# Rebuilding the opening of an attention kernel: a second issuing queue for the constants, three bank pairs for the first maxima, the first statistics on VectorE

### What is the reference?

```python
q_bits = (np.einsum('bhsd,dk->bhsk', q, proj) > 0)      # 6 bits per row
k_bits = (np.einsum('bhsd,dk->bhsk', k, proj) > 0)
mask = q_bucket[:, :, :, None] == k_bucket[:, :, None, :]
scores = np.where(mask, scale * q @ k.T, -1e9)
attn = exp(scores - max); attn = attn / (sum + 1e-9)
x = attn @ v
x = prelu(x @ w_in, alpha) @ w_out
h = x @ w_in2; x = (P(h) / Q(h)) @ w_out2               # P of degree 3, Q of degree 2
```

### What was edited?

For the first head: `raw` is loaded in two halves; the projection comes ready laid out from the host and, with the columns of constants after the two matrices, is issued from ScalarE's queue. Four of the copies into `q1`, `k1` and `k2` and the two of the penalty rows are also issued there. The penalty rows of heads 0 and 1 are made half by GpSimd, half by ScalarE. The first head's maxima are taken over both halves in one reduction, from three pairs of banks in turn; VectorE makes the statistics; their rows are copied half by ScalarE, half by VectorE; the first two score products are issued ahead of the statistics. The bits of head 2 move ahead of the first head's loop. The warming products go from 12, 24, 2 and 14 to 5, 16, 2 and 4. For all heads, the sign of the maximum in the statistics is turned (`k2` has -1 in its rows), and GpSimd's chain there is one operation shorter.

```diff
-WARM = (12, 24, 2, 14)
+WARM = (5, 16, 2, 4)
@@ first head's loop, third step
-                            ([("bits", 2, 0)], []),
+                            ([], []),
@@ sync
-                sp.dma_start(raw[0][:], qk[0]).then_inc(s_raw[0], 16)
-                sp.wait_ge(s_pj0, 1)
-                (two transfers of proj into pj)
-                sp.dma_start(cst[:], consts).then_inc(s_cst, 16)
+                sp.dma_start(raw[0][:, 0:HALF], qk[0][:, 0:HALF]).then_inc(s_raw_left, 16)
+                sp.dma_start(raw[0][:, HALF:S], qk[0][:, HALF:S]).then_inc(s_raw[0], 16)
                 sp.dma_start(raw[1][:], qk[1]).then_inc(s_raw[1], 16)
+                sp.dma_start(cst[:, 0:C_S], consts[:, 0:C_S]).then_inc(s_cst, 16)
+                sp.dma_start(v_raw[0][:], v[0]).then_inc(s_vraw[0], 16)
...
                 fill_a(0, 0)
-                sp.wait_ge(s_ready, 1)
-                fill_b(0, 0)
+                (lo parts into k1[0] and q2[0])
                 load_raw(0, 1)
                 fill_a(1, 0)
+                sp.dma_start(v_raw[1][:], v[1]).then_inc(s_vraw[1], 16)
                 fill_b(1, 0)
                 load_raw(1, 1)
+                (alpha, a and b, which stood ahead of fill_a(0, 0))
                 fill_a(0, 1)
@@ tensor
+                def first_row_max():
+                    pe.wait_ge(s_a_in[0], 64)
+                    for c in range(KC):
+                        if c >= 3:
+                            pe.wait_ge(s_first_max, c - 2)
+                        elif c == 0:
+                            pe.wait_ge(s_a_free, 4)
+                        for i in range(2):
+                            m = pe.matmul(FIRST_BANKS[c % 3][:, i, 0:HALF], qa[0][0:BIT_ROW + 12, c * P:(c + 1) * P],
+                                          ka[0][0:BIT_ROW + 12, i * HALF:(i + 1) * HALF], start=True, stop=True)
+                        m.then_inc(s_first_out, 1)
+                        keep_warm(WARM[2])
...
-                pe.wait_ge(s_zero, 1)
+                pe.wait_ge(s_warm, 1)
                 keep_warm(WARM[0])
-                pe.wait_ge(s_pj, 16 * 2)
-                (bits 0, bits 1, warm, six chunks of head 0 through one bank pair, warm,
-                 turn, scores 0, scores 1, two chunks of head 1)
+                pe.wait_ge(s_pj, 16)
+                use("bits", 0, 0, 0, 0)
+                use("bits", 1, 0, 0, 2)
+                keep_warm(WARM[1])
+                first_row_max()
+                keep_warm(WARM[3])
+                pe.wait_ge(s_b_in[0], 128)
+                pe.wait_ge(s_first_max, KC - 1)
+                scores_one(0, 0)
+                scores_one(0, 1)
+                use("bits", 0, 1, 0, 4)
+                pe.wait_ge(s_cst, 16)
+                pe.wait_ge(s_id, 1)
+                first_turn()
+                use("a", 1, 0, 0, 6)
+                pe.wait_ge(s_ready, 1)
+                pe.wait_ge(s_stat, 16)
+                scores_two(0, 0)
+                scores_two(0, 1)
+                use("a", 1, 0, 1, 8)
@@ scalar
+                act.dma_start(pj[:], proj).then_inc(s_pj, 16)
+                act.dma_start(cst[:, C_S:C_ALL], consts[:, C_S:C_ALL]).then_inc(s_marks, 16)
                 split_qk(0, 0)
+                act.wait_ge(s_marks, 16)
+                first_bit_rows(0)
+                split_qk(1, 0)
+                first_fill_hi()
+                first_bit_rows(1)
                 act.wait_ge(s_cst, 16)
                 nc.scalar.activation(ident[:], cst[:, C_ID:C_ID + P], ACT.Copy).then_inc(s_id, 1)
-                split_qk(1, 0)
+                first_fill_pen()
                 act.wait_ge(s_ready, 1)
                 split_v(0, 0)
                 first_stat_rows()
...
@@ gpsimd
-                bit_rows(0, 0)
+                first_bit_rows(0)
                 split_qk(0, 0)
+                first_bit_rows(1)
+                v_partial(0, 0)
                 pool.wait_ge(s_ready, 1)
-                bit_rows(1, 0)
-                v_partial(0, 0)
                 split_v(0, 0)
                 split_qk(1, 0)
-                row_stats(0, 0)
+                bit_rows(0, 1)
+                v_partial(1, 0)
+                split_qk(0, 1)
@@ vector
+                def first_row_max():
+                    for c in range(KC):
+                        dve.wait_ge(s_first_out, c + 1)
+                        dve.tensor_reduce(top[:, c:c + 1], FIRST_BANKS[c % 3][:, :, 0:HALF], AX.XY,
+                                          ALU.max).then_inc(s_first_max, 1)
...
+                use("bits", 0, 0, 0, 0)
+                use("bits", 1, 0, 0, 2)
+                ones()
+                first_row_max()
+                first_row_stats()
+                use("bits", 0, 1, 0, 4)
+                dve.wait_ge(s_first_turned, 3)
+                dve.tensor_copy(q2[0][STAT_ROW:STAT_END, HALF:S], ps_o[STAT_ROW:STAT_END, 1, 0:HALF]).then_inc(s_stat, 8)
+                use("a", 1, 0, 0, 6)
+                first_sum_parts()
+                use("a", 1, 0, 1, 8)
                 low(0, 0)
```

More of the change, by code:

```diff
@@ L159, in build_program @@
             live = sb("live", [P, KC])
-            neg_max = sb("neg_max", [P, KC])
-            neg_live = sb("neg_live", [P, KC])
+            top_too = sb("top_too", [P, KC])
+            live_max = sb("live_max", [P, KC])
             mcols = [sb(f"mcols{u}", [P, STAT_ROW + STATS * KC], F32R) for u in range(2)]
@@ L175, in build_program @@
             s_ready = sem("s_ready")
-            s_pj0 = sem("s_pj0")
+            s_warm = sem("s_warm")
+            s_marks = sem("s_marks")
+            s_raw_left = sem("s_raw_left")
+            s_pen_right = sem("s_pen_right")
+            s_first_out = sem("s_first_out")
+            s_first_max = sem("s_first_max")
+            s_first_live = sem("s_first_live")
+            s_first_turned = sem("s_first_turned")
+            s_first_sum = sem("s_first_sum")
             s_id = sem("s_id")
@@ L250, in turn_step @@
                 return 3 if isinstance(j, int) and j + u == 0 else 1
-            FIRST = [("bits", 0, 0), ("bits", 1, 0)] + [("a", 0, c) for c in range(KC)] + \
-                    [("m", 0, 0), ("a", 1, 0), ("a", 1, 1)]
+            FIRST = [("bits", 0, 0), ("bits", 1, 0), ("bits", 2, 0), ("a", 1, 0), ("a", 1, 1)]
+            FIRST_BANKS = (ps_a, ps_s[0], ps_o)
             def use_counts():
@@ L323, in fill_a @@
                     sp.wait_ge(s_hi, g + 1)
-                    if not (isinstance(g, int) and g < 2):
+                    if isinstance(g, int) and g == 2:
+                        sp.wait_ge(s_first_out, KC)
+                    elif not (isinstance(g, int) and g < 2):
                         sp.wait_ge(s_a_out, a_chunks_done(g - 2))
@@ L328, in fill_a @@
                     sp.wait_ge(s_pen, g + 1)
+                    if isinstance(g, int) and g < 2:
+                        sp.wait_ge(s_pen_right, g + 1)
                     sp.dma_start(qa[u][BIT_ROW:BIT_ROW + 12].bitcast(F32), pen[u][0:12].bitcast(F32)).then_inc(s_a_in[u], 16)
@@ L430, in use @@
                 def use(kind, slot, jj, c, n):
-                    if kind == "bits":
+                    g = 2 * jj + slot
+                    if kind == "bits" and not (isinstance(g, int) and g == 0):
                         pe.wait_ge(s_raw[slot], 16 * (jj + 1))
-                    elif c == 0:
+                    elif kind == "a" and c == 0:
                         pe.wait_ge(s_a_in[slot], 64 * (jj + 1))
@@ L440, in use @@
                         if kind == "bits":
+                            if isinstance(g, int) and g == 0:
+                                pe.wait_ge((s_raw_left, s_raw[0])[i], 16)
                             m = pe.matmul(ps_a[0:4 * BITS, i, 0:HALF], pj[:], raw[slot][:, half], start=True, stop=True)
@@ L451, in turn @@
                     g = 2 * jj + slot
-                    first = isinstance(g, int) and g == 0
                     pe.wait_ge(s_mcols, g + 1)
                     pe.wait_ge(s_a_free, n - 1)
[L455 to L460, removed]
@@ L461, in turn @@
-                    m.then_inc(s_a_out, 1)
+                    pe.matmul(ps_a[0:TURN_END, 0, 0:P], mcols[slot][:], ident[:], start=True, stop=True).then_inc(s_a_out, 1)
                     pe.wait_ge(s_a_free, n)
                     pe.wait_ge(s_vpart, g + 1)
-                    m = pe.matmul(ps_a[:, 1, HALF:HALF + D], cst[:, C_SEL:C_SEL + P], v_part[slot][:],
-                                  start=True, stop=True)
-                    if first:
+                    pe.matmul(ps_a[:, 1, HALF:HALF + D], cst[:, C_SEL:C_SEL + P], v_part[slot][:],
+                              start=True, stop=True).then_inc(s_a_out, 1)
@@ L467, in turn, with first_turn @@
+                def first_turn():
+                    pe.wait_ge(s_mcols, 1)
+                    pe.wait_ge(s_vpart, 1)
+                    for i in range(2):
                         for c in range(3):
-                            k = STATS * (3 + c)
```

(124 more changed lines are left out.)

45 lines of the change are left out of this document (13 added, 32 removed).

### Where does the old version spend its time?

One profiled execution on the slowest core, in us unless ns is written; L12 is line 12 of the kernel. 1 busy time (PEld: TensorE's weight loads), 2 busy tenths in 40 slices (PEclk: granted clock), 3 DMA queues, 4 the chain that ended last, 5 costly groups with the idle time before them and its releaser, 6 DMA issues.

```text
span 834.0 us, 11608 instructions
## 1 busy us (share of the span) xinstructions
PE 804.7 (96%) x3665; PEld 649.1 (78%) x3665; DVE 559.9 (67%) x886; ACT 416.6 (50%) x639; POOL 278.0 (33%) x365
## 2 busy tenths in 40 slices
PE   8889999999999799999999999999999999999996
PEld 6668878878877688888888888887888788887884
DVE  5568888888876456444344434449888888879885
ACT  1547867777778611102110211037666766667663
POOL 5346755755653599500000066672000000000000
PEclk9989999999999999999999999999999999999999
DMA  6456565565564253200000023320000100010001
GB/s 177 110 141 168 156 173 155 154 172 147 159 152 107 74 163 114 63 1 1 0 1 1 13 76 101 91 88 12 1 1 1 50 0 0 0 50 2 0 1 50
DMA packets 34409, 60.96 MB, mean 73 GB/s; under 512 B 10076, under 2 KB 12612, under 8 KB 34372
## 3 DMA queue, kind: packets, MB, share of 16 engines
q1 hardware_dynamic: 34372, 60.49, 26.9%
HBM read 29.51 MB, written 3.19 MB: 39 GB/s over the span
## 4 chain that ended last, share of the span: by engine, by line
PE 58%; DVE 3%; ACT 2%; issue 1%; DMA 1%; DVEq 0%; ACTq 0%
PE ps_h L1054 30%; PE acc L1073 28%; DMA out<-stage 1%; DVE work L1212 1%; ACT work L1130 0%; DVE num L1200 0%; ACT work L1127 0%; DVE g_lo L1177 0%; DVE work L1206 0%; DVE num L1216 0%; DVE den_q L1193 0%; DVE x_lo L1225 0%; ACT g_hi L1107 0%; ACT work L1116 0%; ACT num L1118 0%
## 5 line engine op out<-in xcount | busy, mean ns | idle before, releaser
L1107 ACT ACTIVATE g_hi<-num 128x512 fp32r<-128x512 f32 x96 | 60.9, 635 | 211.9 <-PE acc L1073 200.3
L1183 DVE TENSOR_SCALAR num<-ps_h,alpha_sb 128x512 f32<-128x512 f32 x48 | 36.1, 751 | 135.4 <-PE ps_h L1054 135.4
L812 DVE TENSOR_REDUCE row_max<-ps_a 128x1 f32<-128x384 f32 x192 | 98.1, 552 | 37.2 <-PE ps_a L444 36.4
L590 ACT ACTIVATE ps_s<-ps_s 128x768 f32<-128x768 f32 x96 | 76.6, 798 | 61.2 <-PE ps_s L487 60.9
L840 DVE TENSOR_TENSOR p_lo<-ps_s,p_hi 128x768 fp32r<-128x768 f32 x96 | 90.8, 948 | 11.0 <-ACT p_hi L597 9.7
L597 ACT ACTIVATE p_hi<-ps_s 128x768 fp32r<-128x768 f32 x96 | 77.8, 811 | 3.4
L1054 PE MATMUL ps_h<-x_hi,w_late_in_hi 128*128 128x512 f32 (+1 forms) x288 | 78.9, 396 | 0.0
L1054 PE MATMUL ps_h<-x_lo,w_late_in_hi 128*128 128x512 f32 (+1 forms) x288 | 78.8, 396 | 0.0
L1054 PE MATMUL ps_h<-x_hi,w_late_in_lo 128*128 128x512 f32 (+1 forms) x288 | 78.8, 396 | 0.0
L1115 ACT ACTIVATE den_q<-ps_h,abs_b 128x512 f32<-128x512 f32 x48 | 33.1, 690 | 87.4 <-PE ps_h L1054 81.2
L1177 DVE TENSOR_TENSOR g_lo<-num,g_hi 128x512 fp32r<-128x512 f32 x96 | 69.8, 727 | 8.2 <-ACT g_hi L1107 1.4
(11 more groups left out here) (137 smaller groups left out, 1719.7 us busy)
## 6 DMA issues: line engine op xcount, KB each, us to landing
stage<-in_w_in SPq DMA_DIRECT2D x26, 256.0 KB, 2.8
stage<-in_w_out SPq DMA_DIRECT2D x26, 256.0 KB, 2.7
raw<-in_qk SPq DMA_DIRECT2D x16, 384.0 KB, 3.1
q<-hi SPq DMA_DIRECT2D x32, 192.0 KB
k<-hi SPq DMA_DIRECT2D x32, 192.0 KB
v_raw<-in_v SPq DMA_DIRECT2D x16, 192.0 KB, 2.9
qa<-hi SPq DMA_DIRECT2D x16, 192.0 KB
ka<-hi SPq DMA_DIRECT2D x16, 192.0 KB
```

The lines of the kernel that those rows point to most:

```text
L590: nc.scalar.activation(p32, p32, ACT.Exp, scale=float(D) ** -0.5).then_inc(s_exp, 1)
L812: dve.tensor_reduce(row_max[slot][:, i, c:c + 1], ps_a[:, i, 0:HALF], AX.X, ALU.max).then_inc(s_a_free, 1)
L1107: nc.scalar.activation(g_hi[f % 2][:], num[f % 4][:], ACT.Copy).then_inc(s_ghi, 1)
L1183: dve.tensor_scalar(num[f % 4][:], h, 0.0, alpha_sb[:, f:f + 1], ALU.min, ALU.mult).then_inc(s_step, 1)
```

### How fast was the old version?

| | before |
|---|---|
| time, median of 3 runs | 836.64 us |
| profiled execution: its own time, its span | 835.8 us, 834.0 us |
| TensorE busy | 804.7 us (96%) |
| VectorE busy | 559.9 us (67%) |
| ScalarE busy | 416.6 us (50%) |
| GpSimd busy | 278.0 us (33%) |
| granted TensorE clock, mean of the span | 0.994 |

### What was expected?

The prediction took TensorE's waits for other engines before the first exp (24.51 us) as the limit. Opening savings of 5.8 us, plus 0.7 in the loop, less 1 for transfers: 836.64 - 5.5 = 831.1 us, range 828 to 834.8.

### What happened to the run time?

About level: a run takes 0.44% less time than it did.

| | before | after |
|---|---|---|
| time, median of 5 runs each | 836.11 us (834.67 to 836.89) | 831.83 us (831.46 to 833.43) |
| profiled execution: its own time, its span | 835.8, 834.0 us | 831.46, 829.7 us |
| TensorE busy in the span | 804.7 us | 800.4 us |
| VectorE busy | 559.9 us | 560.4 us |

The medians are 4.3 us apart; the ratio over all runs is 0.9956, with a 95% interval of 0.9940 to 0.9971. The forecast was 831.1.

What follows compares the result with a forecast made beforehand.

Steps and rivals of the forecast that it cites:

- about 0.7 us more: First head's loop: the third head's bits leave it, saving about 0.7 us beyond the opening's savings.
- The sum of 5.8 us in the opening: Before the first exp: savings of 2 + 1.3 + 0.8 + 1.7 = 5.8 us.
- First sign product at 3.6 us: Opening: the first bit product, held up by the projection, would start at about 3.6 us instead of 5.66, saving 2.
- Penalty rows, 1.3 us more: Opening: penalty product halved over two engines, 1.46 to about 0.75 us, and VectorE's flag from the half; together 1.3 saved.
- The transfers, priced at 1 us: Opening: the same transfers squeezed together on DMA engines already 97% busy from 20 to 25 us; 1 us given back.
- Maxima in 5.7 us: First head's maxima: six reductions over 768 elements take 5.7 us instead of twelve half reductions' 6.49; 0.8 saved.
- From the maxima to the exp, 1.7 us saved: End of maxima to first exp, 4.6 us: about 2.2 saved, less 0.5 for VectorE's bits of the third head.
- The way to slower, 838.5 us: First head: second head's row products wait for queued transfers and the clock falls, giving 838.5 us; chance of slower 0.05.
- That a gain carries to the end: After the opening: TensorE is busy 49.29 of 50 us from 80 to 130, so savings arrive almost whole.

Runs made afterwards that it cites:

- the repeat: The changed kernel as it is, measured once more on another chip beside the kernel before: 833.29 us against 838.15, ratio 0.9936.

### Why the time came out as forecast, though by another road

**The main cause.** Nearly all of the gain hangs on one part of the change that is not the new opening's own speed: the sign bits of the third head, and with them its penalty rows, are made before the first head's loop. In the kernel before, GpSimd made these rows at 39.16 to 40.62 us, and SyncE, which issues in program order, had their two transfers ahead of the statistics of the second head. Those were ready at 40.98 and issued at 42.29; TensorE waited 1.53 us, and the clock then fell to means of 0.59 and 0.73 over two stretches of 5 us. The changed kernel with these penalty rows alone made late took 837.61 us beside 838.01 for the kernel before (ratio 0.9990, interval 0.9968 to 1.0013), with a wait of 2.33 us and the clock at 0.77 and 0.55 behind it; as it stands the changed kernel measured 0.9956 and, on another chip, 0.9936. And the time from the first exp to the end of the first head was 29.2 to 30.4 us in the three kernels with late rows, 23.6 to 25.7 in the four with early rows and the repeat of one. The old opening with the early rows took 833.33 us, the changed kernel beside it 833.29, and the kernel before 838.15; that kernel also filled a wait of 1.51 us of TensorE with the third head's sign products, so its gain is not of the early rows alone.

**Where the 6.25 us of that stretch came from.** From the first exp to the end of the first head it fell from 30.4 to 24.15 us. The wait is 1.53 of it. From the product that needs the statistics to the end of the head were 9.95 us and are 7.49: 2.46, the clock for the most part (value products in pairs of 0.84 us and 0.51). The rest, 2.26, holds, as read and not as tested, the sign products (1.47 us on TensorE) and VectorE's bits (1.17), which left the loop.

**The step that failed: "about 0.7 us more" for the loop.** The forecast saw that the third head's bits leave the first head's loop, and put down their work only. That work was priced well, by one profile each: with the bits in the loop too the stretch was 29.9 us, with only the penalty rows late 29.2. The queue behind the rows and the clock were put at nothing; from 29.2 to 24.15 they are 5 us. The row of the wait and the clock of that stretch stood in the trace before.

**The sum of 5.8 us in the opening, less 1 for the transfers, failed too; 0.43 us arrived in the profiled run.** Point by point:

- First sign product at 3.6 us: it came at 3.47, but the reason given was in part wrong. The projection was said to hold it up. In the kernel before the projection had landed by 4.2 us, and the product stood behind twelve warming products until 5.66. After, the five that are left had ended at 3.33 us and the projection landed at 3.43. Part of the head start was paid back at once: the four sign passes of the first head started 0.64 us apart, against 0.32 before, and took 2.75 us from start to end in place of 1.47. The forecast had no term for this. Whether it comes from fewer warming products or only from the earlier hour was not tried.
- Penalty rows, 1.3 us more: the halves took 0.81 and 0.61 us, but the second half of the bits ran only at 6.26. The load did not hold it up (its second half had landed at 3.79 us); the slow sign passes did, the last of which started at 5.38. In the repeat, where the last one took 0.62 us and not 0.84, the second half ran at 6.09. The last transfer of these rows was issued at 8.59 against 10.34, so 1.75 us ahead and not 3.3.
- The transfers, priced at 1 us: they took back all of it. The first product for the maxima started 4.3 us after the last issue of these rows, against 2.7 before (where warming products ran up to it), so at 12.92 against 13.04. ScalarE's four fills, 192 KB each, were issued from 7.07 to 9.59 us, in among these rows. With the fills issued only after them the product started at 10.93, 2.3 us after the last issue. The Trainium skill, page "DMA: Bandwidth & Descriptors", section "Issuing engines are not separate DMA queues", says that transfers from ScalarE and SyncE run on the same 16 engines and interleave, so that a second issuing engine saves issuing time only. The 4.3 us against 2.7 and the 10.93 agree.
- Maxima in 5.7 us: each of the six took 0.96 us as forecast, but the first three started 1.25 to 1.28 us apart, and from the first product to the last maximum were 6.99 us against 6.86. TensorE had stood idle for 2.06 us, its clock read 0.76 over 13 to 20 us, and its pairs of products took 0.84 us in place of 0.51. In a repeat of the same kernel TensorE stood idle at this place for 1.95 us, the clock stayed at 1.00, and the stretch took 5.93 us: there the 0.8 us forecast came (0.93), and what sets the two profiles apart is the fall of the clock.
- From the maxima to the exp, 1.7 us saved: 0.44. The bits of the third head stood between the statistics (ready at 20.41) and their turning (21.68). With the bits back in the loop, 3.13 us passed here against 4.61 before: 1.48 saved where 2.2 had been put down without them. The bits cost 1.0 us here, not 0.5.

- The way to slower, 838.5 us, with the second head's row products waiting for transfers and the clock falling: they did not wait for transfers (the first started at 22.45 us, TensorE busy up to it), and the falls that came did not outweigh the gain.

**That a gain carries to the end held in part.** Within the attention it did in this pair of profiles: the first head ended 6.7 us earlier and the last one 7.0 us (278.90 against 285.92). In the six other profiles 0.8 to 2.3 us of the lead over the kernel before was lost on that way, and no run shows why. Between attention and the first layer TensorE stands idle for 3.1 us in both; in the profiled run of after the clock fell there, in that of before it did not. Windows of before, then of after, each from about 2.5 us behind the first product of the layer:

```profile
292.00:298.00 6.00, 6.00 (x28) 4.99 (x27) 2.88 (x4) 1.27 (x2) 5.75 (x7) 1.00 0.76 211
```

```profile
285.00:291.00 6.00, 6.00 (x24) 4.83 (x24) 2.51 (x4) 0.63 (x1) 4.86 (x6) 0.87 0.75 197
```

The first three groups of products took 4.41 us against 2.82, another 1.1 us of the lead went behind them, and the span gained 4.3 us in all. The clock fell at this place in every profile but that of the kernel before: with the old opening and early rows (a mean of 0.50 over 284 to 290 us), in the repeat (0.58), and with late rows too. So neither the new opening nor the early rows alone brings it; whether the kernel before is free of it in its other runs, a single profile of it does not tell.

**What stays open.** Whether the new opening is worth anything of its own. Without the early bits it brought the first exp to 21.55 us and measured 0.9987 of before, 0.9962 to 1.0012, which admits nothing as well as 3 us. With them it measured the same as the old opening with early bits, but that kernel had closed a wait that the new one keeps (2.44 us), so the two cannot be set against each other. The forecast time was right by luck: a gain not foreseen in the loop (6.25 us in place of 0.7) stood in for one that did not arrive in the opening (0.43 in place of 4.8), and 2.7 us were lost behind the attention.

### What carries over to other kernels?

A queue that issues in program order makes every later transfer wait for the slowest producer ahead of it: where an engine waits for a transfer, compare when its source was ready with when it was issued, and see what stood in between. A head start for a chain is worth only what its transfers leave: here, moving copies to a second queue put their bytes in among the ones the chain needed, and holding them back until those had landed made them late themselves. Products moved ahead may meet their engine at a slower pace (2.75 us for 1.47 here), and that belongs in the sum. Price a wait of TensorE with the clock that may fall behind it, and not with its own length alone.

### What did the runs show of the hardware that was not expected?

- Short idle times of TensorE were followed by a clock of half speed in some places and not in others. It fell behind the waits for the statistics (1.53, 1.74 and 2.33 us) and behind the 2.06 us for the penalty rows in the changed kernel; waits of 1.56, 1.82 and 1.95 us for the same rows in three other profiles left it at 1.00. Between attention and first layer it fell behind 3.12 us in the changed kernel and not behind 3.11 in the kernel before. Where it fell behind the statistics it cost more than the wait, most of 2.46 us against 1.53.
- ScalarE's table load moved from 0.73 to 3.31 us and stood in front of the first activation, which began at 4.61 in place of 3.78. It began as the first half of `raw` had landed (3.24 us): the first activation now waits for two loads in place of one, and the table load stood behind one of these waits. Two transfers are also issued from ScalarE ahead of it now, but they were issued by 1.62 us. The table load took 1.28 us both times. The Trainium skill, page "ScalarE: Activation LUTs", section "What ACT_TABLE_LOAD costs", gives about 1283 ns for it; the trace agrees.
- The same opening spread from run to run: the first exp of the changed kernel came at 24.08 us in one profile and at 22.61 in another, with the first product for the maxima at 12.92 and 12.74.
